# Waiting for the low probabilities at the third product only, with another share of the subtractions between GpSimd and VectorE

### What does this kernel compute?

```python
# q, k, v: (4, 8, 1152, 64), float32
q_pool = q.reshape(B, H, S // 2, 2, D).mean(axis=3)
scores = scale * np.matmul(q_pool, k.transpose(0, 1, 3, 2))
attn = np.exp(scores - np.max(scores, axis=-1, keepdims=True))
attn = attn / (np.sum(attn, axis=-1, keepdims=True) + 1e-09)
x = np.matmul(attn, v)                       # 576 queries x 64 for each head
h = x @ moe_w_in;  y = (h * sigmoid(h)) @ moe_w_out       # 2304 x 512 -> 2048 -> 512
a, b = y @ w1, y @ w2;  out = ((a * b) @ w3) @ w_out      # 512 -> 1024 -> 1024 -> 512
```

### Which lines change?

TensorE's part 0 of a unit's V products waits for pH first and for pL only ahead of the third product, which is the one that reads it. GpSimd takes the units 1, 2, 5, 7, 10, 11, 15 and 16 of a pair (eight, before: seven), and none in the last pair, where ScalarE writes every exact exp to SBUF and VectorE subtracts from there. In the start the third key block is loaded, rounded and subtracted ahead of the second half of the queries, 16 instead of 22 pairs of filler matmuls are issued, and in the first pair the block of unit 2 moves behind its scores. The row of maxima is padded, so that ScalarE places it with one copy instead of two. In VectorE's and GpSimd's order a few other operations move by a unit.

```diff
--- before.py
+++ after.py
@@ -60,7 +60,7 @@
     ITEMS = len(ITEM)
     ITEM_STEP = {17: 0, 0: 1, **{s: s for s in range(2, 10)}, **{s: s - 1 for s in range(11, 16)}}
     BLOCK_AT = {17: 10, 0: 10, 2: 0, **{s: s + 1 for s in range(3, 10)}, 11: 0, **{s: s - 8 for s in range(12, 16)}}
-    POOL_UNITS = (1, 4, 7, 10, 13, 15, 16)
+    POOL_UNITS = (1, 2, 5, 7, 10, 11, 15, 16)
     RING = 4
     assert NC == 9 and Q <= 1024 and KW <= 512 and ITEMS == QT * KB == 15
 
@@ -109,7 +109,7 @@
             kL = [sb(f"kL{j}", [S], F32R, st) for j in range(2)]
             qH = [sb(f"qH{j}", [QPAD], F32R, st) for j in range(2)]
             qL = [sb(f"qL{j}", [QPAD], F32R, st) for j in range(2)]
-            mrow = [sb(f"mrow{j}", [Q], F32R, st) for j in range(2)]
+            mrow = [sb(f"mrow{j}", [QPAD], F32R, st) for j in range(2)]
             vH = sb("vH", [NC, 3, D], F32R, st)
             vL = sb("vL", [NC, 3, D], F32R, st)
             pF = [sb(f"pF{r}", [2, HALF], F32, st) for r in range(2)]
@@ -269,16 +269,23 @@
 
             return slice(0, min(TILE, TOK - t * TILE))
 
-        LO_POOL = len(POOL_UNITS) * PAIRS - 1
+        LO_POOL = len(POOL_UNITS) * (PAIRS - 1)
+        LAST = UNITS * (PAIRS - 1)
         LO_DVE = ALL - LO_POOL
 
         def by_pool(n):
 
-            return n % UNITS in POOL_UNITS and n != ALL - 2
+            return n < LAST and n % UNITS in POOL_UNITS
 
         def pool_order(n):
 
-            return n // UNITS * len(POOL_UNITS) + sum(1 for u in POOL_UNITS if u < n % UNITS) - (n == ALL - 1)
+            if n >= LAST:
+                return LO_POOL
+            return n // UNITS * len(POOL_UNITS) + sum(1 for u in POOL_UNITS if u < n % UNITS)
+
+        IN_SBUF = [n for n in range(ALL) if by_pool(n) or n >= LAST]
+        SLOT = {n: i % 2 for i, n in enumerate(IN_SBUF)}
+        SLOT_BEFORE = {n: IN_SBUF[i - 2] for i, n in enumerate(IN_SBUF) if i >= 2}
 
         def lo_done(n):
 
@@ -366,8 +373,8 @@
             first_q(0)
             first_k(0)
             first_k(1)
+            first_k(2)
             first_q(1)
-            first_k(2)
             sp.dma_start(consts[:], consts_in).then_inc(consts_loaded, 16)
             load_v(0)
             load_q(1)
@@ -381,10 +388,10 @@
                     load_k(p + 2)
                 if p > 0:
                     pack_sums(p - 1)
+                if p > 0:
+                    spread_rsums(p - 1)
                 if p + 1 < PAIRS:
                     load_v(p + 1)
-                if p > 0:
-                    spread_rsums(p - 1)
 
             sp.wait_ge(winL_ready, PAIRS)
             for c in range(C1):
@@ -461,7 +468,7 @@
                 pool.wait_ge(pH_ready, n + 1)
                 need(pool, pv_done, 2 * (n - RING + 1))
                 r = n % RING
-                pool.tensor_tensor(pL[r][:], pF[pool_order(n) % 2][:], pH[r][:].bitcast(F32), ALU.subtract
+                pool.tensor_tensor(pL[r][:], pF[SLOT[n]][:], pH[r][:].bitcast(F32), ALU.subtract
                                    ).then_inc(pL_pool, 1)
 
             def w_lo(i):
@@ -488,10 +495,10 @@
             pool.memset(vH[:, :, 1, :].bitcast(F32), 1.0).then_inc(const_ready, 1)
             pool.wait_ge(kL_ready, 1)
             k_lo(0, 1)
+            k_lo(0, 2)
             pool.wait_ge(q_first[1], 16)
             pool.tensor_tensor(qsum[:, qhalf(1)], qraw[:, 0, qhalf(1)], qraw[:, 1, qhalf(1)], ALU.add
                                ).then_inc(q_summed, 1)
-            k_lo(0, 2)
             pool.wait_ge(qL_ready, 1)
             q_lo(0, 1)
             v_lo(0, 0)
@@ -501,39 +508,44 @@
             v_lo(0, 1)
             k_lo(1, 1)
 
-            for p in range(PAIRS):
-                first, more, more2 = p == 0, p + 1 < PAIRS, p + 2 < PAIRS
+            for p in range(PAIRS - 1):
+                first, more2 = p == 0, p + 2 < PAIRS
                 n = UNITS * p
-                if more:
-                    k_lo(p + 1, 2)
+                k_lo(p + 1, 2)
                 p_lo(n + 1)
+                p_lo(n + 2)
                 if not first:
                     v_lo(p, 1)
-                if more:
-                    q_lo(p + 1, 1)
-                p_lo(n + 4)
+                q_lo(p + 1, 1)
+                p_lo(n + 5)
                 v_lo(p, 2)
                 if more2:
                     sum_q(p + 2)
                 p_lo(n + 7)
                 w_lo(p)
-                p_lo(n + 10)
                 if more2:
                     q_lo(p + 2, 0)
                 if not first:
-                    normalize(p - 1, 1, (qL_ready, 2 * (p + 2) + 1) if more2 else lo_done(n + 10))
+                    normalize(p - 1, 1, (qL_ready, 2 * (p + 2) + 1) if more2 else (winL_ready, p + 1))
+                p_lo(n + 10)
+                p_lo(n + 11)
+                if not first:
                     normalize(p - 1, 0, (normalized, 2 * p - 1))
-                p_lo(n + 13)
                 if more2:
                     k_lo(p + 2, 0)
                 p_lo(n + 15)
-                if by_pool(n + 16):
-                    p_lo(n + 16)
-                if more:
-                    v_lo(p + 1, 0)
+                p_lo(n + 16)
+                v_lo(p + 1, 0)
                 if more2:
                     k_lo(p + 2, 1)
-            normalize(PAIRS - 1, 1, lo_done(ALL - 3))
+
+            p = PAIRS - 1
+            v_lo(p, 1)
+            v_lo(p, 2)
+            w_lo(p)
+            normalize(p - 1, 1, (winL_ready, PAIRS))
+            normalize(p - 1, 0, (normalized, 2 * p - 1))
+            normalize(PAIRS - 1, 1, (normalized, 2 * p))
             normalize(PAIRS - 1, 0, (normalized, 2 * PAIRS - 1))
 
 
@@ -556,9 +568,10 @@
                     place_even(between)
                 if n % NC == 1 and n > NC:
                     take_o((n - NC) // UNITS, (n - NC) // NC % 2)
-                if by_pool(n):
-                    need(act, pL_pool, pool_order(n) - 1)
-                    act.activation(pF[pool_order(n) % 2][:], scores, ACT.Exp, scale=SCALE).then_inc(pF_ready, 1)
+                if n in SLOT:
+                    if n in SLOT_BEFORE:
+                        act.wait_ge(*lo_done(SLOT_BEFORE[n]))
+                    act.activation(pF[SLOT[n]][:], scores, ACT.Exp, scale=SCALE).then_inc(pF_ready, 1)
                 else:
                     act.activation(scores, scores, ACT.Exp, scale=SCALE).then_inc(pF_ready, 1)
 
@@ -566,10 +579,8 @@
 
                 act.wait_ge(m_turned, 2 * (p + 1))
                 need(act, st_scored, 2 * UNITS * (p - 1))
-                last = Q // P * P
-                act.copy(mrow[p % 2][:, 0:last].rearrange("p (t e d) -> p t e d", e=2, d=D)[:, :, 0, :],
-                         pairbank[0][:, 0, 0:last // 2].rearrange("p (t d) -> p t d", d=D)).then_inc(m_placed_even, 1)
-                act.copy(mrow[p % 2][:, last:Q], pairbank[0][:, 0, last // 2:last // 2 + D]).then_inc(m_placed_even, 1)
+                act.copy(mrow[p % 2][:].rearrange("p (t e d) -> p t e d", e=2, d=D)[:, :, 0, :],
+                         pairbank[0][:, 0, 0:QT * D].rearrange("p (t d) -> p t d", d=D)).then_inc(m_placed_even, 1)
 
             def q_hi(p, a):
                 act.wait_ge(*((q_first_summed, 1) if (p, a) == (0, 0) else (q_summed, p + 1)))
@@ -589,8 +600,8 @@
             q_hi(0, 0)
             k_hi(0, 0)
             k_hi(0, 1)
+            k_hi(0, 2)
             q_hi(0, 1)
-            k_hi(0, 2)
             act.wait_ge(consts_loaded, 16)
             act.copy(identR[:], consts[:, 0, :]).then_inc(const_ready, 1)
             act.copy(selR[:], consts[:, 1, :]).then_inc(const_ready, 1)
@@ -765,7 +776,8 @@
                 dve.wait_ge(pF_ready, n + 1)
                 dve.wait_ge(pH_ready, n + 1)
                 need(dve, pv_done, 2 * (n - RING + 1))
-                dve.tensor_tensor(pL[r][:], stbank[n % 2], pH[r][:].bitcast(F32), ALU.subtract).then_inc(pL_dve, 1)
+                exact = pF[SLOT[n]][:] if n in SLOT else stbank[n % 2]
+                dve.tensor_tensor(pL[r][:], exact, pH[r][:].bitcast(F32), ALU.subtract).then_inc(pL_dve, 1)
 
             def w_hi(i):
                 dve.wait_ge(wstage_loaded, 16 * (i + 1))
@@ -819,14 +831,14 @@
                         take_o(p, 0)
                     if u == 16 and more:
                         reduce_max(p + 1)
+                    if u == LAG + 1 and not first:
+                        v_hi(p, 1)
                     if n > 0 and not by_pool(n - 1):
                         p_lo(n - 1)
                     if u == 16 and more:
                         negate_hi(p + 1)
                         negate_lo(p + 1)
-                    if u == 2 and not first:
-                        v_hi(p, 1)
-                    if u == 5:
+                    if u == 6:
                         v_hi(p, 2)
                     if u == 5 and not first:
                         guard_sums(p - 1)
@@ -985,10 +997,10 @@
 
                 n, a, c, j = UNITS * p + u, u // NC, u % NC, p % 2
```

(14 more changed lines are left out.)

### Where does the old version spend its time?

How to read it: one execution, slowest core, us unless ns; L and a number is a source line. 1 busy time by engine, 2 the same in 40 slices (tenths; PEclk the granted TensorE clock), 3 DMA queues, 4 the chain that set the end, 5 groups by cost and what they waited for, 6 DMA issues and landing times.

```text
span 1291.0 us, 26235 instructions
## 1 busy us (share of the span) xinstructions
PE 1279.6 (99%) x10980; PEld 1152.0 (89%) x10980; DVE 604.9 (47%) x904; ACT 588.9 (46%) x1081; POOL 364.6 (28%) x312
## 2 busy tenths in 40 slices
PE   8999999999999999999999999999999999999999
PEld 6999999999999999888888888888988888888888
DVE  6788788888887878443212111111156222222222
ACT  3777777777777776743322222222245212121111
POOL 4566766666666666510000000000000000000000
PEclk9999999999999999999999999999999999999999
DMA  4222222222222211021000000001052000000001
GB/s 141 66 69 64 71 75 74 75 74 75 75 74 74 75 56 38 20 67 49 17 1 1 1 1 1 1 1 49 2 180 98 1 1 34 1 33 1 33 5 46
DMA packets 26007, 58.60 MB, mean 45 GB/s; under 512 B 7200, under 2 KB 8736, under 8 KB 25888
## 3 DMA queue, kind: packets, MB, share of 16 engines
q1 hardware_dynamic: 25888, 56.91, 13.9%
HBM read 52.04 MB, written 4.79 MB: 44 GB/s over the span
## 4 chain that ended last, share of the span: by engine, by line
PE 97%; DVE 1%; POOL 0%; DMA 0%; issue 0%; ACT 0%; SPq 0%; POOLq 0%; DVEq 0%; ACTq 0%
PE psum L945 19%; PE psum L946 19%; PE psum L947 19%; PE psum L1021 18%; PE psum L962 10%; PE psum L998 9%; PE psum L1000 3%; DVE mx L734 1%; PE psum L973 1%; DMA kraw<-in_kT 0%; POOL pL L464 0%; POOL kL L450 0%; ACT pH L554 0%; PE psum L1031 0%; POOL qsum L492 0%
## 5 line engine op out<-in xcount | busy, mean ns | idle before, releaser
L734 DVE TENSOR_REDUCE mx<-psum 128x2 f32<-128x768 f32 x240 | 228.5, 957 | 72.0 <-PE psum L962 69.8
L554 ACT ACTIVATE pH<-psum 128x576 fp32r<-128x576 f32 x288 | 187.9, 653 | 145.6 <-PE psum L1000 142.7
L464 POOL TENSOR_TENSOR pL<-pF,pH 128x576 fp32r<-128x576 f32 x111 | 158.3, 1426 | 148.2 <-ACT pF L561 148.1
L876 DVE TENSOR_TENSOR gL<-gF,gH 128x512 fp32r<-128x512 f32 (+1 forms) x80 | 52.2, 653 | 310.3 <-ACT gH L636 310.3
L1021 PE MATMUL psum<-pH,vH 64*128 64x288 f32 x1152 | 187.9, 297 | 1.9 <-POOL pL L464 0.9
L1021 PE MATMUL psum<-pH,vL 64*128 64x288 f32 x1152 | 185.6, 292 | 0.0
L1021 PE MATMUL psum<-pL,vH 64*128 64x288 f32 x1152 | 185.4, 292 | 0.0
L633 ACT ACTIVATE gF<-psum 128x512 f32<-128x512 f32 (+1 forms) x80 | 44.4, 556 | 269.8 <-PE psum L947 269.8
L768 DVE TENSOR_TENSOR pL<-psum,pH 128x576 fp32r<-128x576 f32 x177 | 132.8, 750 | 35.1 <-ACT psum L563 35.1
L1021 PEld LDWEIGHTS psum<-pH,vH 64*128 64x128 f32 x1152 | 123.5, 185 | 4.4 <-POOL pL L464 1.6
L1021 PEld LDWEIGHTS psum<-pH,vL 64*128 64x128 f32 x1152 | 123.9, 185 | 0.0
(11 more groups left out here) (104 smaller groups left out, 2799.0 us busy)
## 6 DMA issues: line engine op xcount, KB each, us to landing
vraw<-in_v SPq DMA_DIRECT2D x16, 576.0 KB, 4.6
qraw<-in_qT SPq DMA_DIRECT2D x15, 576.0 KB, 5.0
kraw<-in_kT SPq DMA_DIRECT2D x15, 576.0 KB, 3.8
rsums<-recips SPq DMA_DIRECT2D x32, 144.0 KB, 3.1
wstage<-in_w_in SPq DMA_DIRECT2D x16, 256.0 KB, 4.6
fstage<-in_w3T SPq DMA_DIRECT2D x8, 512.0 KB, 4.7
w12stage<-in_w SPq DMA_DIRECT2D x8, 512.0 KB, 4.7
outT<-oS SPq DMA_DIRECT2D x4, 1024.0 KB, 4.2
```

Source lines behind the costliest of these rows:

```text
L464: pool.tensor_tensor(pL[r][:], pF[pool_order(n) % 2][:], pH[r][:].bitcast(F32), ALU.subtract).then_inc(pL_pool, 1)
L554: act.activation(pH[r][:], scores, ACT.Exp, scale=SCALE).then_inc(pH_ready, 1)
L734: dve.tensor_reduce(mx[:, qt, :, kb], bank[:, :, 0:KW], AX.X, ALU.max).then_inc(max_taken, 1)
L876: dve.tensor_tensor(gL[r][:, w], gF[:, w], gH[r][:, w].bitcast(F32), ALU.subtract).then_inc(gL_ready, 1)
```

### How fast was the old version?

| what | value |
|---|---|
| time, median of 3 runs | 1292.6 us (1292.46 to 1293.97) |
| the profiled execution's own time | 1292.74 us |
| its span in the profile | 1291.0 us |
| TensorE busy | 1279.6 us (99%) |
| VectorE busy | 604.9 us (47%) |
| ScalarE busy | 588.9 us (46%) |
| GpSimd busy | 364.6 us (28%) |
| granted clock | 1.00 |

### What was expected?

TensorE was taken to bound the attention; 1292.6 us less 2.2 (full pairs), 1.4 (start and first pair) and 1.0 (last pair) gave 1288.0 us, between 1284.5 and 1291.0 in 8 of 10 cases.

### What happened to the run time?

The edit saved 1.0% of the run time.

The time is 1280.0 us (median of 5 runs, 1279.46 to 1280.76) against 1292.69 us before; the ratio is 0.9899, 95% interval 0.9887 to 0.991. The profiled execution's span is 1278.6 us, 12.4 less. The prediction was 1288.0 us, with a range that began at 1284.5.

A forecast was written before the change was run, and what follows sets the result against it.

The forecast's parts named there:

- TensorE bounds the attention: Full pairs, 32 to 525 us: TensorE is busy 492.45 of 493.00 us, so almost no idle time is left to remove.
- I put both together at 0.15 us a pair, 2.2 us over 15 pairs: Full pairs: gain from V products waiting for low probabilities and score blocks starting late, 0.15 us a pair, 2.2 in all.
- The second kind: Full pairs: a block of scores for the maxima begins 0.23 us late, behind VectorE's reduction; its gain depends on VectorE.
- the first kind: Full pairs: a V product waiting for low probabilities takes 0.35 us instead of 0.29 to 0.30; the later wait removes this.
- VectorE's relief: Full pairs: VectorE loses one subtraction of 0.75 us in each pair, on which the late score blocks depend.
- The later wait: V products: the low part gets 0.26 us more, two pairs of matmuls, which removes the stretched products waiting for it.
- The start: Start and first pair: earlier first block, no third key block wait, and the moved block together gain 1.4 us.
- The third key block's wait of 1.32 us: Start: this wait costs VectorE about 0.5 us and goes with the new order.
- The block moved behind unit 2's scores: First pair: the moved block fills about 0.5 us of the waits of the kind that shows 0.65 us.
- The last pair: Last pair: idle 1.76 of 31.00 us, mostly before V products waiting for low parts; 1.0 us of it is gained.
- The way to slower: Full pairs: GpSimd late once or twice, 0.3 us each, plus second wait's cost, about 1296 us; slower by over 0.2%: 0.07.
- The second wait: Every unit's V products: it breaks the overlap of weight loads, part of the slower case of about 1296 us.

### Why was the prediction right in its direction and wrong in its size?

**The main cause.** The change is 12.7 us faster mainly because the subtractions of the units 2 and 11 left VectorE. They waited there for ScalarE's exact exp, and the reductions of the next pair's blocks of scores stood behind them. TensorE has one pair of PSUM banks for these blocks, so it met each late reduction one block later. With all of the change but GpSimd's old units the kernel took 1292.27 us, as before (ratio 0.9994, 0.9985 to 1.0003), with 33.36 us a pair; with the new units 32.50 us. 0.74 of these 0.86 us stood at the blocks 4 and 12, behind those reductions, and at the scores of the units 4 and 13, whose banks those subtractions read. (Unit 5 left and the units 4 and 13 came back with them, and no run parts the five.) The other way round, the kernel before with the new units, the new order of VectorE and GpSimd and the earlier sums took 1283.86 us.

A second part goes with it. 0.22 of the 0.73 us by which TensorE was late in each pair before were at block 3, behind a reduction that stood behind a V copy. Moving this copy alone gave nothing (1292.62 us), because unit 2's subtraction still stood behind it and block 4 was then later. How much the new units would give with the copy in its old place was not run.

**TensorE bounds the attention: right.** In the full pairs it was busy 492.45 of 493.00 us, and 11.5 us were gained there all the same. They hid in longer distances between matmuls that still overlapped, as the prediction said.

**The step that failed: "I put both together at 0.15 us a pair, 2.2 us over 15 pairs".** "Both" were two kinds of stretched matmuls: the products with V that wait for low parts, and the blocks of scores for the maxima that start late, behind VectorE's reduction. The gain is 0.76 us in each of 13 pairs (432.34 to 422.50 us), 11.5 us with the other two full pairs. The second kind was seen once, 0.23 us in front of one block's weight load, and not followed through a whole pair: three blocks were late, 0.15, 0.06 and 0.19 us, each with another 0.08 behind its first product, 0.63 us together. Two places of 0.05, one of them of the first kind, make it 0.73 us a pair. The kind was right, the term was five times too small.

**Why it was taken for small.** The prediction gave VectorE's relief as one subtraction of 0.75 us less in each pair. The amount came as said, VectorE's busy time fell by 0.82 us a pair, but it was 26.75 of some 33 us before and could spare that. What counted is the place. Unit 2's subtraction could not start before ScalarE's exact exp: VectorE was idle for 0.51 us, then in it for 0.76, and the reduction behind it started 1.04 us after its block's first matmul instead of 0.75.

**The later wait: right that it removes the first kind, the products with V that wait for low parts; alone that is worth nothing.** Added alone to the kernel before it gave 1292.97 us, ratio 1.0 (0.999 to 1.0009): unit 10's 0.05 us went, and the scores of unit 13 came later by as much. On top of the rest it is worth 2.5 us (1282.53 without it, 1280.0 with it). With the new units the waits for low parts are longer: without the later wait 0.10 us at unit 10, 0.05 before the change, and 0.07 at unit 1, none before; the later wait covers them.

**The start: 1.4 us were expected, 0.1 came.** The third key block's wait of 1.32 us did go. But with 16 pairs of fillers TensorE stands idle for 0.96 us in front of the first block, which begins 0.28 us earlier and not 0.4, and the blocks up to 9.3 us take 0.32 us a product instead of 0.17. All three kernels with the new start show such a slow stretch between 6.2 and 11.5 us, and none of the five with the old start does. Pair 0's scores start at 23.39 instead of 23.49 us. In kernels with the old start they began anywhere from 22.95 to 23.49 us, so 0.1 is no gain that can be told. The block moved behind unit 2's scores did not remove the wait of 0.65 us near 26 us; pair 0 got 0.86 us shorter, 0.10 more than the others.

**The last pair: 1.0 us expected, 0.74 measured** (30.95 to 30.21). That was the right kind and near in size. The same last pair took 29.84 us in the kernel with GpSimd's old units and 29.97 in the one without the later wait, so the size is known to some 0.4 us only.

**The way to slower was real in one half.** The prediction named a GpSimd that delivers late, some 0.3 us once or twice a pair, together with a cost of the second wait in every unit, 1296 us. The second wait costs nothing that shows: with it alone the kernel took 1292.97 us. A late GpSimd does. With the new units and the new order but the reciprocal sums still behind the load of V in the DMA queue, GpSimd waited 3.26 us for the sums in one of the pairs and TensorE then 1.75 us for unit 10's low part, 1.72 us a pair on average, and the kernel took 1315.53 us. The whole change avoids this by issuing the sums first, a part of it that the prediction didn't weigh at all.

### What carries over to other kernels?

- In an in-order queue, ask of each operation not how long it takes but what it waits for and what stands behind it. An operation that waits for a third engine belongs behind the one that frees the busiest engine's banks, or on another engine: here the change without its new share of the subtractions gave nothing of the 12.7 us.
- Where the bounding engine reads as 99.9% busy, compare the starts of its instructions through one whole period with their usual distance, and ask at each late place what it waited for. The places that the change cleared add up to 0.73 us a pair, and 0.76 was gained. The bare sum of the excess would have promised too much: another 0.35 us at five places stayed.
- A reordering can need a change in another queue. Take the parts one by one and together before judging any: the later wait gave nothing alone and 2.5 us on top of the rest, and the new units and order without the swap in the DMA queue cost 22.8 us.

### What did the runs show that was not expected?

VectorE's subtraction reads PSUM and SBUF in the full pairs and takes 0.75 us at any time, though GpSimd is busy three quarters of it: after the change all 140 that the profile counts from 57 to 510 us lie between 747 and 758 ns. In the last pair both of its inputs are in SBUF, and 5 of 18 took 1.20 to 1.99 us. Every one of the five started while GpSimd was in an operation. Two others started before GpSimd's and kept 0.75 and 0.76 us; there GpSimd's took 1.46 and 1.87 us instead of 1.01 and 1.29. VectorE's and GpSimd's rows of tiles after, the first with min, median and max in ns:

```profile
L780 DVE TENSOR_TENSOR pL<-psum,pH x140: 747/748/758, 57.7 to 506.6; 128x576 fp32r<-128x576 f32 x140
```

```profile
L780 DVE TENSOR_TENSOR pL<-pF,pH x18: 745/759/1990, 513.1 to 538.7; 128x576 fp32r<-128x576 f32 x18
```

```profile
528.65 5.27 DVE L780 TENSOR_TENSOR pL<-pF,pH 128x576 fp32r<-128x576 f32 x4 [0.67 <-ACT pF L574]
```

```profile
528.48 1.44 POOL L485 TENSOR_TENSOR xT<-tmpB,rsums 64x576 f32<-64x576 f32 x1 [2.01 <-DMA rsums<-recips]
530.09 1.74 POOL L485 TENSOR_TENSOR xT<-tmpA,rsums 64x576 f32<-64x576 f32 x1 [0.17 <-POOL xT L485]
```

The four subtractions from 528.65 us take 5.27 us together, two of them 1.88 and 1.99 while the two normalizations run. The Trainium skill, "SBUF — State Buffer", section "Summary: rules for kernel authors", says that when a VectorE operation has two SBUF inputs and a GpSimd operation reads SBUF, the second to issue is blocked until the first is done. The five long ones and the two long ones of GpSimd agree with it, and so do the 140 of constant length, which have one input in PSUM. TensorE's only two waits for low parts in the last pair, 0.45 and 0.32 us, end at 530.59 and 532.50 us, right behind the two longest of these subtractions. So this took back a part of what the SBUF buffers gave there; how much wasn't measured by itself.

The speed of TensorE in the start differs with what it did just before. After the 44 filler matmuls of the old start the first block's products followed one another every 0.17 us (384 columns, the 2.4 GHz level). After 32 fillers and 0.96 us of idle time they came every 0.32 us, the distance of the 1.2 GHz level, until 9.3 us. The profile has no clock record before 9.57 us here, so the 1.00 that it lists for this stretch shows nothing. In the kernel with all but the later wait the same start gave 0.17 us at 6.5 us, and 0.32 after a wait of 0.54 us for the low part of K at 8.1 us, and there the record exists: the granted clock is 0.50 (third number from the end).

```profile
8.08:11.49 3.41, 3.37 (x21) 3.37 (x22) 2.83 (x4) 1.66 (x5) 2.81 (x4) 0.50 0.31 76
```

Stretches of 3.4 us at 0.50 follow waits elsewhere too. With the later wait alone one began at 27.3 us, at the end of a wait of 1.15 us, and pair 0 took 1.1 us longer. With the new units and order and the late sums two began, each within 1.3 us of the end of a wait of 3.01 or 2.56 us, and none behind the eight waits of 1.07 to 2.01 us in the same 13 pairs.
